# Fused attention and two expert layers on one core: first dense layers from slot 23 instead of 25, ScalarE's order in even slots changed, x rounded in two steps

**Profile.** One profiled execution on the slowest core, in us unless ns is written; L12 is line 12 of the kernel. 1 busy time (PEld: TensorE's weight loads), 2 busy tenths in 40 slices (PEclk: granted clock), 3 DMA queues, 4 the chain that ended last, 5 costly groups with the idle time before them and its releaser, 6 DMA issues.

```text
span 1255.2 us, 23932 instructions
## 1 busy us (share of the span) xinstructions
PE 1172.6 (93%) x8096; PEld 1036.5 (83%) x8096; DVE 902.8 (72%) x1998; ACT 743.0 (59%) x1651; POOL 680.0 (54%) x714
## 2 busy tenths in 40 slices
PE   4666799999999999999999999999999999998998
PEld 2455699899799899889989979999777888887886
DVE  7999999999999998998999998600661554334400
ACT  5778788777688777778777667622114343433342
POOL 4766666545556545465655544521116776667833
PEclk9968899999999999999999999999989999999999
DMA  5232122411241321131141123051245234454100
GB/s 138 64 93 57 30 72 60 107 34 23 72 106 30 91 66 35 42 101 48 50 106 33 28 63 84 6 181 72 78 153 185 85 116 176 178 180 163 39 10 12
DMA packets 156405, 102.50 MB, mean 82 GB/s; under 512 B 86717, under 2 KB 135869, under 8 KB 156288
## 3 DMA queue, kind: packets, MB, share of 16 engines
q1 hardware_dynamic: 148784, 84.77, 23.4%
q0 software_dynamic: 4000, 11.28, 2.5%
q10 hardware_dynamic: 3504, 4.93, 1.1%
HBM read 91.50 MB, written 11.27 MB: 82 GB/s over the span
## 4 chain that ended last, share of the span: by engine, by line
PE 84%; ACT 3%; POOL 3%; issue 3%; DVE 2%; POOLq 1%; ACTq 0%; DVEq 0%; SPq 0%
PE mB L1337 24%; PE mB L1350 14%; PE oB L1414 7%; PE sB L1569 7%; PE mB L1569 6%; PE sB L1391 6%; PE tB L1450 6%; PE mB L1574 3%; PE sB L1574 3%; PE tB L1609 2%; PE oB L1435 1%; PE tB L1291 1%; PE mB L1360 1%; DVE e_lo L924 1%; PE oB L1561 1%
## 5 line engine op out<-in xcount | busy, mean ns | idle before, releaser
L878 DVE MAX8 top<-work 128x8 f32<-128x576 f32 x432 | 304.1, 746 | 0.0
L690 POOL TENSOR_TENSOR score<-score,under 128x576 f32<-128x576 f32 x144 | 185.5, 1288 | 104.8 <-ACT under L1162 104.2
L1337 PE MATMUL mB<-x_hi,w_hi 128*128 128x256 f32 (+1 forms) x768 | 235.7, 307 | 3.6 <-POOL x_lo L731 2.1
L1337 PE MATMUL mB<-x_hi,w_lo 128*128 128x256 f32 (+1 forms) x768 | 228.4, 297 | 0.0
L1337 PE MATMUL mB<-x_lo,w_hi 128*128 128x256 f32 (+1 forms) x768 | 228.3, 297 | 0.0
L890 DVE MATCH_REPLACE8 work<-top,work 128x576 f32<-128x576 f32 x288 | 211.8, 743 | 0.0
L1350 PE MATMUL mB<-hT,wo 128*128 128x256 f32 (+1 forms) x768 | 195.1, 406 | 0.0
L1350 PEld LDWEIGHTS mB<-hT,wo 128*128 128x128 f32 x768 | 142.0, 190 | 35.1
L923 DVE CAST e_hi<-e_raw 128x4096 fp32r<-128x4096 f32 x16 | 48.4, 3026 | 162.2 <-SPq L663 114.7
L725 POOL TENSOR_TENSOR hT<-hT,b_sb 128x256 f32<-128x256 f32 (+1 forms) x96 | 78.9, 823 | 133.0 <-ACT b_sb L1101 132.1
L1337 PEld LDWEIGHTS mB<-x_hi,w_hi 128*128 128x128 f32 x768 | 146.7, 191 | 4.2 <-issue 2.5
(11 more groups left out here) (183 smaller groups left out, 2407.8 us busy)
## 6 DMA issues: line engine op xcount, KB each, us to landing
e_raw<-in_moe_w_dram SPq DMA_DIRECT2D x16, 2048.0 KB, 11.7
wo<-in_moe_w_out_dram SPq DMA_DIRECT2D x32, 768.0 KB, 4.9
vsb<-in_v_dram SPq DMA_DIRECT2D x64, 128.0 KB, 2.5
qraw<-in_q_dram SPq DMA_DIRECT2D x63, 64.0 KB, 2.1
kraw<-in_k_dram SPq DMA_DIRECT2D x31, 128.0 KB, 2.5
rows_dram<-yrow ACTq DMA_DIRECT2D x15, 256.0 KB, 2.1
hT<-in_moe_w_a_dram SPq DMA_DIRECT2D x12, 256.0 KB, 3.6
hT<-in_moe_w_b_dram SPq DMA_DIRECT2D x12, 256.0 KB, 2.9
```

What stands on the lines that cost most here:

```text
L690: pool.tensor_tensor(tile_scores(m), tile_scores(m), under[:, :], ALU.subtract).then_inc(masked, 1)
L878: ins = dve.max(best8, src)
L1337: ins = pe.matmul(bank[:, 0:size], ww[:, w, kk, at], x[:, kk, 0:size], start=n == 0, stop=n == 3 * KD - 1)
```

**Timings so far.**

- median of 3 runs: 1260.19 us (1258.74 to 1262.23)
- profiled execution: 1257.1 us, span 1255.2 us
- TensorE busy: 1172.6 us, 93% of the span
- VectorE busy: 902.8 us, 72% (search: 0 to 800 us)
- ScalarE busy: 743.0 us, 59%
- GpSimd busy: 680.0 us, 54%
- chain that ended last: TensorE 84%, ScalarE 3%, GpSimd 3%, issue 3%, VectorE 2%

**Computes.**

```python
def attn(q, k, v):                       # (4, 8, 576, 64), float32
    scores = q @ k.T / sqrt(64)
    kth = np.partition(scores, -32, axis=-1)[..., -32:-31]
    scores = np.where(scores >= kth, scores, -1e9)
    p = exp(scores - max);  p = p / (sum(p) + 1e-9)
    return p @ v
x = attn(q, k, v) as (2304, 512)         # 4 batches of 576 tokens
x = ((x @ w_a) * (x @ w_b)) @ w_out      # 512 -> 1536 -> 512
logits = x @ w_gate                      # 8 experts, the best one per token
out = gate * (relu(x @ w1[e]) @ w2[e])   # 512 -> 1024 -> 512
```

**Change tried.** The first dense work of batch 0 is planned from slot 23 instead of 25 (`A_FIRST`), until the same slot 8 of batch 1. For this, x of the first 256 tokens is rounded in two steps in batch 0: three of four pairs of heads in slot 20, the fourth at the beginning of slot 23, where ScalarE's copy and GpSimd's scaling of the last output stand first in the slot. The pieces of w_a and w_b come by thirds of the 1536 columns, w_a and w_b in turn by columns, and TensorE waits only for the third that it reads; they are staged in `wo` instead of `hT`, and `w_out` is loaded after them. In even slots of batch 0 before slot 23, ScalarE makes the threshold step after it has copied the turned block and the scores, not before.

```diff
--- before.py
+++ after.py
@@ -38,7 +38,7 @@
 
 HEADS_FIRST, HEADS_REST = 4, 5
 A_FROM, B_FROM = 28, 9
-A_FIRST = 25
+A_FIRST = 23
 
 
 def dense_plan(slots, n_ff, n_d, sizes, posts, a_from):
@@ -163,7 +163,7 @@
         B_RING = 3
         b_sb = sb1("b_sb", [P, B_RING, WIDEST])
         hT = sb1("hT", [P, KF, WIDEST])
-        stage_w = hT[:, :, :].rearrange("p k c -> p (k c)")
+        stage_w = wo[:, :, :, :].rearrange("p j k n -> p (j k n)")
         STAGES = 6
         yT = sb1("yT", [P, KD, WIDEST])
         yrow = sb1("yrow", [TP, DM])
@@ -309,6 +309,10 @@
         out_done = [sem(f"out_done{j}") for j in range(Y2)]
 
 
+        def piece_of(w):
+
+            return w // KD % 2, w % KD, w // (2 * KD)
+
         FIRST_PLACE = [mB[:, i, :] for i in range(3)] + [tB[:, 512:1024]]
 
         UNIT, TILE, BEGIN = [], [], []
@@ -512,7 +516,14 @@
         BASE_AT = Y_END[KD - 2]
         AT_TAIL = slice(REST, P)
 
+        TURN_END = [BEGIN[u + 1] - 1 for u in range(PAIRS)]
         X_SLOT = (BEGIN[PAIRS] + LAG_X, LAG_X - 1)
+        ROUND_FIRST = (TURN_END[2] + LAG_V + 3, TURN_END[3] + LAG_V + 2)
+
+        def x_count(batch, c):
+
+            return 2 * batch + c + 2
+
         INITS = 6
 
 
@@ -572,14 +583,16 @@
 
                 if w >= STAGES:
                     sp.wait_ge(w_low, w - STAGES + 1)
-                src, kk, c = (w_a, w_b)[w // (3 * KD)], w // 3 % KD, w % 3
+                which, kk, c = piece_of(w)
                 sp.dma_start(stage_w[:, w % STAGES * PIECE:(w % STAGES + 1) * PIECE],
-                             src[kk * P:(kk + 1) * P, c * PIECE:(c + 1) * PIECE]).then_inc(piece_in[w % STAGES], 16)
+                             (w_a, w_b)[which][kk * P:(kk + 1) * P, c * PIECE:(c + 1) * PIECE]).then_inc(piece_in[w % STAGES], 16)
 
             def load_wo(batch, c, d):
                 i = (2 * batch + c) * KD + d - 2
                 if i >= 0:
                     made(sp, ("y", i // KD % 2, i % KD), i // KD // 2 + 1)
+                else:
+                    sp.wait_ge(w_low, PIECES)
                 sp.dma_start(wo[:, d % 2, :, :], w_out[:, d * P:(d + 1) * P].rearrange("(k p) n -> p k n", p=P)
                              ).then_inc(wo_in[d % 2], 16)
 
@@ -638,8 +651,8 @@
                         load_piece(s + 4)
                     if g == B and s == 10:
 
-                        sp.wait_ge(x_high, 2 * B)
-                        sp.wait_ge(x_low, 2 * B)
+                        sp.wait_ge(x_high, x_count(B - 1, 1))
+                        sp.wait_ge(x_low, x_count(B - 1, 1))
                         load_expert(0)
 
             def load_expert(e):
@@ -725,15 +738,22 @@
                         pool.tensor_tensor(hT[:, f, 0:SIZES[c]], hT[:, f, 0:SIZES[c]], b_sb[:, f % B_RING, 0:SIZES[c]],
                                            ALU.mult).then_inc(mlp_hidden, 1)
 
-            def lower_x(chunk, c):
-
-                pool.wait_ge(x_high, chunk + 1)
+            def lower_x(batch, c):
+
+                pool.wait_ge(x_high, x_count(batch, c))
                 pool.tensor_tensor(x_lo[:, :, 0:SIZES[c]], xT[:, :, FROM[c]:FROM[c] + SIZES[c]],
                                    x_hi[:, :, 0:SIZES[c]].bitcast(F32), ALU.subtract).then_inc(x_low, 1)
 
+            def lower_first_x(step):
+
+                of = (slice(0, PAIRS - 1), slice(PAIRS - 1, PAIRS))[step]
+                pool.wait_ge(x_high, step + 1)
+                pool.tensor_tensor(x_lo[:, of, 0:SIZES[0]], xT[:, of, 0:SIZES[0]],
+                                   x_hi[:, of, 0:SIZES[0]].bitcast(F32), ALU.subtract).then_inc(x_low, 1)
+
             def routing_tables():
-                pool.wait_ge(x_high, 2 * B)
-                pool.wait_ge(x_low, 2 * B)
+                pool.wait_ge(x_high, x_count(B - 1, 1))
+                pool.wait_ge(x_low, x_count(B - 1, 1))
                 pool.iota(rank8[:, :], pattern=[[-1, E]], base=E, channel_multiplier=0,
                           allow_small_or_imprecise_dtypes=True).then_inc(pool_set, 1)
                 pool.memset(ones[:, :], 1.0).then_inc(pool_set, 1)
@@ -755,26 +775,33 @@
 
             def batch(g):
                 for s in range(SLOTS):
+                    early = g == 0 and s == ROUND_FIRST[1]
+                    if early:
+                        scale_x(spread_at(g, s))
+                    if g == 0 and s in ROUND_FIRST:
+                        lower_first_x(ROUND_FIRST.index(s))
                     mask(stage(g, s, LAG_EXP))
                     w = s - FIRST_SPLIT if g == 0 else -1
                     if 0 <= w < PIECES:
 
                         pool.wait_ge(w_high, w + 1)
-                        at = w % 3 * PIECE
-                        pool.tensor_tensor(w_lo[:, w // (3 * KD), w // 3 % KD, at:at + PIECE],
+                        which, kk, c = piece_of(w)
+                        at = slice(c * PIECE, (c + 1) * PIECE)
+                        pool.tensor_tensor(w_lo[:, which, kk, at],
                                            stage_w[:, w % STAGES * PIECE:(w % STAGES + 1) * PIECE],
-                                           w_hi[:, w // (3 * KD), w // 3 % KD, at:at + PIECE].bitcast(F32),
+                                           w_hi[:, which, kk, at].bitcast(F32),
                                            ALU.subtract).then_inc(w_low, 1)
                     what = turning(g, s)
                     if what:
                         lower_qk(what)
                     widen(stage(g, s, LAG_V))
-                    scale_x(spread_at(g, s))
+                    if not early:
+                        scale_x(spread_at(g, s))
                     hidden(dense_units(g, s))
-                    if s == X_SLOT[0] and g < B:
-                        lower_x(2 * g, 0)
+                    if s == X_SLOT[0] and 0 < g < B:
+                        lower_x(g, 0)
                     if s == X_SLOT[1] and g > 0:
-                        lower_x(2 * g - 1, 1)
+                        lower_x(g - 1, 1)
                     if s == X_SLOT[1] and g == B:
                         routing_tables()
 
@@ -1124,6 +1151,29 @@
                     made(act, ("b", 1 - c, KF - 1), batch + 1 if c else batch)
                 act.copy(x_hi[:, :, 0:SIZES[c]], xT[:, :, FROM[c]:FROM[c] + SIZES[c]]).then_inc(x_high, 1)
 
+            def round_first_x(step):
+
+                of = (slice(0, PAIRS - 1), slice(PAIRS - 1, PAIRS))[step]
+                act.wait_ge(x_copied, (NX_FIRST * (PAIRS - 1) // PAIRS, NX_FIRST)[step])
+                act.copy(x_hi[:, of, 0:SIZES[0]], xT[:, of, 0:SIZES[0]]).then_inc(x_high, 1)
+
+            def copy_out(got):
+
+                if not got:
+                    return
+                hf, m, n = got
+                turn, slot = turn_no(hf, m), (turn_no(hf, m) - 1) % 2
+                at = slot * 2 * P
+                act.wait_ge(rec_spread, turn)
+                if turn > 2:
+                    act.wait_ge(x_copied, turn - 2)
+                if TILE[m] == MIXED:
+                    act.copy(ox[:, slot, :].rearrange("p (h c) -> p h c", h=2)[:, :, 0:REST],
+                             oB[:, at:at + 2 * P].rearrange("p (h c) -> p h c", h=2)[:, :, 0:REST]
+                             ).then_inc(o_copied, 1)
+                else:
+                    act.copy(ox[:, slot, :], oB[:, at:at + 2 * P]).then_inc(o_copied, 1)
+
             def copy_scores(got):
 
                 if not got:
@@ -1142,18 +1192,26 @@
             def batch(g):
                 for s in range(SLOTS):
 
+                    early = g == 0 and s == ROUND_FIRST[1]
                     if s % 2:
                         copy_scores(stage(g, s, 0))
 
+                    if early:
+                        copy_out(spread_at(g, s))
+                    if g == 0 and s in ROUND_FIRST:
+                        round_first_x(ROUND_FIRST.index(s))
+
                     w = s - FIRST_SPLIT if g == 0 else -1
                     if 0 <= w < PIECES:
-                        at = w % 3 * PIECE
+                        which, kk, c = piece_of(w)
                         act.wait_ge(piece_in[w % STAGES], 16 * (w // STAGES + 1))
-                        act.copy(w_hi[:, w // (3 * KD), w // 3 % KD, at:at + PIECE],
+                        act.copy(w_hi[:, which, kk, c * PIECE:(c + 1) * PIECE],
                                  stage_w[:, w % STAGES * PIECE:(w % STAGES + 1) * PIECE]).then_inc(w_high, 1)
 
-                    got = stage(g, s, LAG_EXP)
-                    if got:
+                    def threshold(got):
+
+                        if not got:
+                            return
                         _, m, n = got
 
                         act.wait_ge(edge_ready, n + 1)
@@ -1161,6 +1219,10 @@
                             act.wait_ge(masked, n)
                         act.activation(under[:, :], tile_scores(m), ACT.Relu,
                                        bias=edge[:, m % RING:m % RING + 1], scale=-STEEP).then_inc(under_done, 1)
+
```

(27 more changed lines are left out.)

**After the run.** Run time stayed within half a per cent, up by 0.35%.

The changed kernel takes 1263.74 us (1261.27 to 1266.38, 14 runs) against 1259.12 us (1256.77 to 1262.23, 14 runs) before, taken beside it: ratio 1.0035, 95% interval 1.0025 to 1.0046. It is slower by 4.6 us between the medians. The forecast was 1255.8 us.

What follows compares the result with a forecast made beforehand. VectorE and TensorE share the bound; time is TensorE's work plus its idle time. Gains of 3.4 + 1.5 us, less 1 us, plus 0.5 us: net about 4.4 us, so 1255.8 us, range 1251.5 to 1260.5.

Steps and rivals of the forecast that it cites:

- the moves on ScalarE and GpSimd: Score copies, x rounding, staging and piece order move work where VectorE bounds; slot 23 starts on time, perhaps 0.5 us gained.
- the strongest rival: Later threshold delays mask, exponential, transposes, or slot 23's score copy waits; VectorE loses 2 us in several slots: 1264 us; slower 0.08.
- The early start: Dense work two slots earlier, over 22 slots instead of 20: gaps filled plus faster clock, less 1 us for VectorE.
- TensorE's gaps filled: In the two new slots and the 5 us before, dense work fills TensorE idle time: 3.4 us gained.
- a clock that rises sooner: Denser work lifts TensorE's clock sooner around the dense start, making attention products there some 1.5 us shorter.
- the term of 1 us: Later, with less dense work per slot, VectorE, full until 250 us, may hold TensorE: 1 us taken off.
- The start near 129 us: Dense work was to begin two slots earlier, near 129 us instead of 139.2 us.

Runs made afterwards that it cites:

- the filler: Eight identity transposes added at the end of TensorE's slots 1 to 22 of batch 0, to the kernel before: 1254.14 us; to it with the new order: 1263.01 us.

**Why the prediction was wrong.**

The main cause of the measured 4.6 us is ScalarE's new order in the even slots below 23 of the first batch. In those slots the threshold step was put behind the copy of TensorE's turned block, for which ScalarE waits. With that order undone, and all else of the change kept, the kernel took 1255.5 us instead of 1263.7 (the kernel before, beside it, 1258.3); put alone into the kernel before, the order cost 5.3 us (1263.7 against 1258.3).

The step that failed is the one that priced the moves on ScalarE and GpSimd. The prediction said that score copies ahead of the threshold move work of engines that are off the path, where VectorE bounds, and counted them with the rounding of x as a gain of 0.5 us. VectorE is indeed nearly full there (24.93 of 25 us from 25 to 50 us and from 50 to 75), but the threshold step is the head of a loop, as the program and the waits show: GpSimd's mask waits for it, and GpSimd's low parts of keys and queries come behind the mask in its queue; TensorE's scores wait for those, its turn comes behind the scores, and ScalarE's copy waits for the turn. With the threshold behind that copy the loop closes on itself. At 50 us the step ran 6.5 us later (52.66 us against 46.20). In the stretch from 25 to 130 us GpSimd's waits for the threshold's result grew from 18.1 to 29.8 us, and TensorE's for the keys from 9.5 to 12.1 us (first before, then changed; with the old order put back they were 16.9 and 10.0 us):

```profile
POOL score L690 <- ACT under L1162: 18.1, 14, 3.7
PE sB L1391 <- POOL keys L680: 9.5, 3, 4.0
```

```profile
POOL score L703 <- ACT under L1220: 29.8, 15, 4.5
PE sB L1445 <- POOL keys L693: 12.1, 3, 4.5
```

The other way round was in the prediction as the strongest rival: a later threshold that delays mask, exponential and transposes, with 1264 us. It was named with its mechanism and nearly its time, and given too little weight: the chance of slower was put at 0.08. The trace before had the number that should have raised it, the 2.38 us that ScalarE waited for the turned block in an even slot, right behind a threshold step that did not have to wait.

The Trainium skill says in "PSUM — Partial Sum Buffer", section "Engine vs sequencer instructions", that the queues of ScalarE, VectorE and GpSimd are strict FIFO. The traces agree: in the even slot at 50 us the threshold, whose inputs were ready (VectorE's threshold value at 43.8 us, GpSimd's last mask at 46.4), does not pass the copy that stands ahead of it, while that copy waits 3.74 us.

The early start was forecast at 3.9 us: 3.4 us of TensorE's gaps filled, plus 1.5 us from a clock that rises sooner, less 1 us because VectorE may hold the thinner dense work later. With the old order, dense work from slot 23 took 1255.5 us and from slot 25 1259.0 us, so it gave 3.5 us. The parts came out otherwise, and that the total is near is in part luck. Windows of these two kernels' profiles, first from slot 23, then from slot 25:

```profile
135.00:140.00 5.00, 5.00 (x44) 5.00 (x43) 4.97 (x14) 4.14 (x9) 4.26 (x5) 1.00 0.00 2
200.00:225.00 25.00, 22.34 (x157) 19.31 (x155) 24.93 (x60) 19.23 (x49) 14.00 (x21) 1.00 0.32 79
```

```profile
135.00:140.00 5.00, 3.72 (x25) 3.06 (x26) 4.97 (x12) 4.37 (x10) 4.47 (x6) 0.50 0.02 5
200.00:225.00 25.00, 24.88 (x191) 22.27 (x186) 24.93 (x63) 20.16 (x52) 14.11 (x20) 1.00 0.31 74
```

In the first 200 us the early start filled 2.6 us of TensorE's idle time (141.7 us busy against 139.1, with 58 and 55 us of the 200 at the half clock, 1.2 GHz instead of 2.4). From 200 to 225 us it gave 2.5 us of it back: with less dense work per slot TensorE waited there 1.7 us for GpSimd's copy of the reciprocals, which VectorE makes, and 0.6 us for a score copy, while VectorE was full; with slot 25 its matmuls had no such wait there. So the term of 1 us was mis-sized, and over the whole span TensorE's idle time is the same in both (79.9 and 79.8 us). The clock did rise sooner: it was at its full level from 135 to 145 us, against 0.50 and 0.96 with slot 25, and 0.77 and 0.66 in the kernel before. When VectorE begins the search of tile 96, counted through all 144 from 0, near 535 us, only 0.9 us of gain is left; the spans of the two profiles differ by 2.3 us. The rest arises behind 860 us, where the profile with slot 23 spent 17.1 us at the half clock and the other 20.5 until 1180 us. No run ties that to the change.

The start near 129 us was wrong too. It was 131.2 us with the old order, and 136.7 us in the changed kernel, whose exponentials of slots 20 to 23 came 5 to 6 us later than with the old order. There the first dense products ran at the half clock (0.50 from 130 to 140 us), and one more gap of VectorE, 2.6 us, opened behind them at 144 us.

The half clock looks like a rival, as the changed kernel spent 75 us at it in the first 200 us against 44 us. It isn't the cause: with eight idle transposes per slot added to keep TensorE busier, the new order still cost 8.9 us (1263.0 against 1254.1) with the half clock at 48 and 41 us, and 5.5 of these by tile 96, where it cost 6.6 us without the transposes. By "TensorE: Matmul & The Clock Gate", section "Terms", of the Trainium skill the penalty of throttled time is about that time times (1 - K/N), the share of clock pulses withheld, here one half, which as an estimate makes 15.5 us of the 31 us that were added. The trace does not show that in the span, which grew 4.6 us, nor in TensorE's busy time, which grew 4.4 us: TensorE idled in much of that time (it was busy for 31.7 of the 50 us from 50 to 100 us).

The loss is not made up later because TensorE is almost full behind the first dense products (594.4 of the 600 us from 200 to 800 us, with and without the new order): with the new order alone ScalarE's exponential stands 6.6 us later than before in every slot from 26 to 42, and still in the last of the 144.

Between the medians the order costs 8.2 us in the changed kernel (taken on two chips), 8.9 us with the filler and 5.3 us alone. By tile 96 the three costs are closer in the profiles: 6.9, 5.5 and 6.6 us, so the half-clock start of the dense work in the changed kernel and the gap at 144 us cost it little there, some 0.3 us. The differences arise in the main behind the attention stage, where stretches at the half clock lie differently in each profile (from 860 to 1180 us 20.5 us of them with the filler and the new order, 10.2 us with the filler and the old). What stays open is whether the order or chance places them: each profile is one execution, and no run took them away.

**What to carry to other kernels.**

Before an instruction is put behind another in an in-order queue, read what the one ahead waits for and follow what it releases: if the chain comes back to that wait through other engines, the move can cost time although the engine has slack in its busy share (here ScalarE, busy 59% of the span). Where a saturated stage follows, measure a change ahead of it by how late that stage starts and by a fixed tile in its middle, not by the gaps of the engine that bounds the stage ahead. Follow a filled gap further on too: here 2.6 us filled before 200 us were given back by 225 us. And split a change with several parts into its parts: here the rest of the change made the kernel 2.8 us faster (1255.5 against 1258.3 us), which one line of it hid.

**What the runs showed of the hardware that was not expected.**

Eight extra 128x128 transposes per slot on TensorE, 176 in all and of no use to the result, made the kernel before 3.8 us faster (1254.1 against 1257.9 us; ratio 0.9974, 0.9963 to 0.9986). The granted clock between 50 and 100 us was 0.88 instead of 0.76, VectorE lost the 2.4 us gap that it had there, and the dense work started 1.8 us earlier (137.4 against 139.2 us). The time at the half clock in the first 200 us was nearly the same (41 us against 44 us), but it lay elsewhere; that its place is what counts fits these numbers and was not tried by itself. At tile 96 the gain is 1.8 us; the spans of the profiles differ by 3.4 us, and the rest arises behind 860 us, far from the transposes, where the half clock took 10.2 us instead of 13.7 until 1180 us.
